# Top-32 attention with a gated product: the split of the next key part moved from the end of a slot to behind the guard

## The chip, the cores and the metric

The kernel runs on one core of one Trainium2 chip. The metric is the device time of one execution in microseconds, as the median of several runs. Every time below is in microseconds (us) unless marked ns.

## The reference, cut to what matters

```python
# q, k, v: batch 4, heads 8, seq 576, head_dim 64; tokens 2304, d_model 512, d_ff 1536
scores = q @ k.T / 8                                # 576x576 for each of 32 heads
kth    = np.partition(scores, -32)[..., -32:-31]    # the 32nd largest of each row
scores = np.where(scores >= kth, scores, -1e9)
attn   = softmax(scores)
x      = (attn @ v) put back to tokens x 512
out    = ((x @ w_a) * (x @ w_b)) @ w_out            # the gated product
```

## The kernel before, in words

**Units and slots.** Attention is cut into 72 units. A unit is a block of 128 query rows of a pair of heads (or the 64 rows left over at the end of two pairs). The program of each engine is written by hand as a loop over slots; in slot s VectorE (DVE) finds the top 32 of unit s, TensorE (PE) makes the scores of unit s+1, ScalarE (ACT) and GpSimd (POOL) finish the softmax of unit s-1, and PE multiplies the probabilities of unit s-2 by v. There are 72 such slots for DVE, and two more for the rest to drain.

**DVE in a slot.** Three times it finds eight maxima for both halves (L887) and takes them out (L904), then finds the last eight, and then writes `keep`, a 0 or -3e38 for each score, with two `tensor_scalar` instructions (`below`, L919). In the middle of the slot stands `invert(s-1)` (L914), the reciprocal of the row sums of the unit before, which waits for ACT's guard.

**The way from keep to invert.** POOL adds `keep` to the scores (`masked`, L810, one per half), ACT takes the exponentials (`exps`, L655) and adds 1e-9 to the sums (`guard`, L663), and DVE inverts. Then ACT multiplies (`normalise`, L670), PE transposes the probabilities (L484), ACT copies them (`copy_probs_t`, L678), and PE multiplies by v (`probs_v`, L501).

**Three-part products.** All large products are made of high and low parts (a float32 value rounded to a shorter type, and the rest), so everything is first split. For the gated product: steps `a` and `b` (12 matmuls each, L536) and `o` (6 matmuls, L551), 4 or 5 of them in a slot from slot 9 on. Between them ACT copies the two products (`copy_ab`, L694), POOL multiplies them (L816), ACT rounds (`hidden_hi`, L699), and POOL subtracts for the low part (L820); `o` needs the last.

In an even slot the steps are o, a, b, o, a; in an odd one b, o, a, b. So in an even slot POOL's multiplication stands behind the two `masked` and `shifts`, and ACT waits for it with `hidden_hi` between the first copy of scores and the first `normalise`. In an odd slot ACT's `copy_ab` of the first b stands between the two exponentials, and `hidden_hi` near the end of the slot.

**Keys.** The keys of a pair of heads come in two parts, a (5 blocks, buffer k_rows_a) and b (4 blocks, k_rows_b); there are 32 parts n in all. A part is loaded (SyncE, `load_k`), split by ACT (`split_k`, a cast, L610) and POOL (`split_k`, the subtraction, L794), transposed by PE (`k_transposes`, L420, which waits for POOL's klo_ready and, as it is placed, for ACT's copy of the queries), and copied by ACT (`copy_k`, L619). `PREP_SLOT[n]` is the slot in which part n is transposed. Parts 4 to 7 are for slots 0 and 1; the others stand in three stretches, which the text calls A (parts 8 to 15, slots 13 to 19), B (16 to 23, slots 30 to 37) and C (24 to 31, slots 47 to 53), mostly one part in a slot.

`split_early(n)` is true where the buffer of part n has been free for two slots; such a part is split one slot before its own, the others in their own:

```python
def split_early(n):
    return n >= 2 * KB and PREP_SLOT[n - 2] <= PREP_SLOT[n] - 2
```

It is true for all parts from 8 on but 11, 12, 27 and 28.

**Weights.** In slots 0 to 9 ACT (L604) and POOL (L789) also split the 36 chunks of the weights, which come through a ring of three buffers (`load_w`, L331): a chunk is loaded when POOL has subtracted the one three before.

Of the kernel before, what the change touches and what calls it, by code (L numbers as in the profile page):

```python
# [6 lines left out]
def topk_attention_gated_product(nc, q, k, v, w_parts, xs, out):  # L7
# [72 lines left out]
    for b in range(1, BATCHES):  # L80
        late = NU
        slots = []
        for p in range(KB - 1, -1, -1):
            n = b * KB + p - KPAIRS
# [9 lines left out]
    def preps_at(s):  # L94
        return [n for n in range(NPREPS) if PREP_SLOT[n] == s]

    def split_early(n):

        return n >= 2 * KB and PREP_SLOT[n - 2] <= PREP_SLOT[n] - 2
# [46 lines left out]
    with ExitStack() as ctx:  # L146
# [111 lines left out]
        def wait(eng, s, value):  # L258
            if value > 0:
                eng.wait_ge(s, value)  # L260

        def unit(u):
            return 0 <= u < NU
# [9 lines left out]
        for g in range(GROUPS):  # L273
            pieces = []
            for t in range(GT):
                tokens = TOKEN_OF[g * G + t * P:g * G + (t + 1) * P]
                at = 0
                while at < P:
                    n = 1
# [319 lines left out]
        def _(act):  # L599
# [6 lines left out]
            def split_k(n):  # L606
                part = n % 2
                act.wait_ge(ld_k[part], 16 * (n // 2 + 1) * (3 - 2 * part))
                rows = k_rows[part]
                A.copy(rows[:, :, 0, :].bitcast(fp32r), rows[:, :, 1, :]).then_inc(khi_ready, 1)  # L610
# [38 lines left out]
            def exps(u, j):  # L649
                if not unit(u):  # L650
                    return
                row = scores[:, u % ROWS, j, 0:S]
                act.wait_ge(mask_done, 2 * u + j + 1)
                act.wait_ge(shift_ready, u + 1)
                A.activation(row, row, ACT.Exp, bias=neg_max[:, u % 2, j:j + 1], scale=SCALE,  # L655
                             accum_out=sums[:, u % 2, j:j + 1]).then_inc(e_ready, 1)
# [87 lines left out]
            for s in range(FIRST, LAST):  # L744
                mine = preps_at(s)
                exps(s - 1, 0)
                between(s, 0)
                exps(s - 1, 1)
                guard(s - 1)
                for n in mine:  # L750
                    if not split_early(n):
                        split_k(n)
                x_out(s - 2, x_hi, pv_done, xhi_done)
                copy_q(s + 2, 0)
                copy_scores(s + 1, 0)
                between(s, 1)
                normalise(s - 1, 0)
                x_out(s - 2, x_lo, xsub_done, xlo_done)
                copy_q(s + 2, 1)
                copy_scores(s + 1, 1)  # L760
                if mine:
                    copy_k(mine[0])
                normalise(s - 1, 1)
                for n in preps_at(s + 1):
                    if split_early(n):
                        split_k(n)
                between(s, 2)
                if len(mine) > 1:
                    copy_k(mine[1])
                copy_probs_t(s - 1, 0)  # L770
                between(s, 3)
                copy_probs_t(s - 1, 1)
                between(s, 4)
# [3 lines left out]
        @block.gpsimd  # L777
        def _(pool):
            V = nc.gpsimd

            def split_lo(c):
                pool.wait_ge(w_hi_done, c + 1)
                if c < LOW:
                    to = w_lo[:, c, :]
                else:
                    n = c - LOW
                    wait(pool, st_wo[n % RING], 16 * (n // RING))
                    to = wo_lo[:, n % RING, :]
                V.tensor_tensor(to, stage[:, c % STAGES, :], w_hi[:, c, :], ALU.subtract).then_inc(w_lo_done, 1)  # L789

            def split_k(n):
                pool.wait_ge(khi_ready, n + 1)
                rows = k_rows[n % 2]
                V.tensor_tensor(rows[:, :, 1, :], rows[:, :, 1, :], rows[:, :, 0, :], ALU.subtract  # L794
                                ).then_inc(klo_ready, 1)

            def shifts(u):
                if not unit(u):
                    return
                pool.wait_ge(max_ready, 2 * u + 2)  # L800
                wait(pool, e_ready, 2 * (u - 2) + 2)
                V.tensor_scalar(neg_max[:, u % 2, :], best[:, u % 2, :, 0], -SCALE, None, ALU.mult
                                ).then_inc(shift_ready, 1)

            def masked(u, j):
                if not unit(u):
                    return
                row = scores[:, u % ROWS, j, 0:S]
                pool.wait_ge(keep_ready[j], u + 1)
                V.tensor_tensor(row, row, keep[:, j, :], ALU.add).then_inc(mask_done, 1)  # L810

            def after_step(n):
                F = n // 3
                if n % 3 == 2 and F < NFS:
                    pool.wait_ge(ab_copied, F + 1)
                    V.tensor_tensor(ab[:, F % 2, 0, :], ab[:, F % 2, 0, :], ab[:, F % 2, 1, :], ALU.mult  # L816
                                    ).then_inc(h_ready, 1)
                if n % 3 == 0 and 1 <= F <= NFS:
                    wait(pool, h_hi_ready, F)
                    V.tensor_tensor(h_lo[:, (F - 1) % 2, :], ab[:, (F - 1) % 2, 0, :], h_hi[:, (F - 1) % 2, :],  # L820
                                    ALU.subtract).then_inc(h_lo_ready, 1)

            def between(s, part):
                for n in steps_of(s)[part]:
                    after_step(n)

            def splits(s, part):
                for c in w_of(s, part):
                    split_lo(c)

            V.memset(ident[:], 0.0).then_inc(s_ident, 1)
            pool.wait_ge(s_ident, 1)
            V.affine_select(out=ident[:], in_=ident[:], compare_op=ALU.not_equal, fill=1.0, base=0,
                            pattern=[[-1, P]], channel_multiplier=1).then_inc(s_ident, 1)
            for n in range(2, 4):
                split_k(n)
            for s in range(FIRST, LAST):
                masked(s - 1, 0)
                masked(s - 1, 1)
                shifts(s)  # L840
                between(s - 1, 4)
                splits(s - 1, 3)
                between(s, 0)
                splits(s, 0)
                for n in preps_at(s):
                    if not split_early(n):
                        split_k(n)
                between(s, 1)
                splits(s, 1)
                for n in preps_at(s + 1):  # L850
                    if split_early(n):
                        split_k(n)
                between(s, 2)
                splits(s, 2)
                between(s, 3)
            between(LAST - 1, 4)
            for n in range(N_SLOTTED, len(STEPS)):
                after_step(n)
# [110 lines left out]
```

## Time and profile before

| | |
|---|---|
| runs | 875.44 median of 3 (873.91 to 876.31) |
| the profiled execution | 875.8, its span 874.0 |
| PE busy / weight loads | 814.9 (93%) / 734.0 (84%) |
| DVE busy | 780.9 (89%) |
| ACT busy | 623.4 (71%) |
| POOL busy | 455.5 (52%) |
| chain that ended last | DVE 51%, PE 31%, issue 10% |

The profile is one execution. Busy time is given as a share of the span. The chain is followed back from the last instruction to whatever released each step. DVE works until about 802 us; then PE does the rest of the gated product alone.

### The profile page before, as it was taken

The page shows a single profiled execution, that of the slowest core. Times are in us where ns is not written, and L with a number is a line of the kernel's source. Part 1 is how long each engine was busy: PE and PEld are TensorE (multiplying, and loading weights), DVE is VectorE, ACT ScalarE, POOL GpSimd, SP SyncE. Part 2 cuts the span into 40 slices and gives each one's busy share as a digit, 9 for nine tenths or more (in the row PEclk, how much of TensorE's full clock was granted, in tenths as well). Part 3 has the DMA queues.
Part 4 walks back from the last instruction along what each step waited for, and adds up shares of the span by engine and source line. Part 5 has one row for each costly group of instructions (what it writes and reads, how often), then busy time and mean ns, then how long its engine had stood idle before and what let it go on. Part 6 is the DMA issues. An engine that isn't in the chain of part 4 may idle for free.

```text
span 874.0 us, 19133 instructions
## 1 busy us (share of the span) xinstructions
PE 814.9 (93%) x6576; PEld 734.0 (84%) x6576; DVE 780.9 (89%) x1663; ACT 623.4 (71%) x1416; POOL 455.5 (52%) x504
## 2 busy tenths in 40 slices
PE   6666679999999999999999999999999999999997
PEld 4455568889899998898899999898999998898996
DVE  7899999998999999999999999999999999995000
ACT  5787777777877777778777777787777777775222
POOL 2677754555544455555554455655445445544332
PEclk9966689999999999999999999999999999999999
DMA  4635552222522232224422322233323222311332
GB/s 124 152 110 164 194 164 56 75 75 75 147 80 68 73 97 74 73 80 128 107 77 73 91 68 74 73 106 89 95 74 103 68 68 68 91 55 56 109 91 85
DMA packets 133520, 81.48 MB, mean 93 GB/s; under 512 B 82736, under 2 KB 110384, under 8 KB 133424
## 3 DMA queue, kind: packets, MB, share of 16 engines
q1 hardware_dynamic: 132880, 80.12, 33.0%
q8 instruction: 54, 0.88, 0.4%
q14 instruction: 42, 0.34, 0.1%
q10 hardware_dynamic: 544, 0.13, 0.1%
HBM read 70.78 MB, written 9.44 MB: 92 GB/s over the span
## 4 chain that ended last, share of the span: by engine, by line
DVE 51%; PE 31%; issue 10%; ACT 4%; POOL 2%; DMA 1%; SPq 0%; ACTq 0%
DVE work L904 25%; DVE best L887 20%; PE ps L536 12%; PE ps L551 6%; DVE keep L919 6%; PE ps L462 3%; PE ps L501 3%; PE ps L484 2%; PE ps L420 2%; POOL scores L810 2%; PE ps L434 1%; ACT scores L670 1%; ACT q_t L635 1%; DMA k_rows_b<-in_k 1%; PE ps L442 0%
## 5 line engine op out<-in xcount | busy, mean ns | idle before, releaser
L887 DVE MAX8 best<-work 128x8 f32<-128x576 f32 x432 | 304.7, 747 | 0.0
L536 PE MATMUL ps<-x_hi,w_hi 128*128 128x256 f32 x864 | 251.4, 291 | 0.9 <-ACT x_lo L688 0.9
L810 POOL TENSOR_TENSOR scores<-scores,keep 128x576 f32<-128x576 f32 x144 | 214.7, 1510 | 58.5 <-DVE keep L919 58.5
L536 PE MATMUL ps<-x_lo,w_hi 128*128 128x256 f32 x864 | 243.2, 281 | 0.0
L904 DVE MATCH_REPLACE8 work<-best,work 128x576 f32<-128x576 f32 x288 | 212.8, 743 | 0.0
L536 PE MATMUL ps<-x_hi,w_lo 128*128 128x256 f32 x648 | 182.4, 281 | 0.0
L536 PEld LDWEIGHTS ps<-x_hi,w_hi 128*128 128x128 f32 x864 | 163.0, 189 | 2.2 <-ACT x_lo L688 1.4
L820 POOL TENSOR_TENSOR h_lo<-ab,h_hi 128x256 fp32r<-128x256 f32 x108 | 81.0, 750 | 158.5 <-ACT h_hi L699 158.5
L536 PEld LDWEIGHTS ps<-x_lo,w_hi 128*128 128x128 f32 x864 | 163.2, 189 | 0.5
L655 ACT ACTIVATE scores<-scores,neg_max 128x576 f32<-128x576 f32 x144 | 111.9, 778 | 68.0 <-POOL scores L810 67.2
L462 PE MATMUL ps<-k_t,q_t 128*128 128x288 f32 x632 | 121.2, 320 | 4.9 <-ACT scores L643 4.9
L678 ACT COPY probs_t<-ps 128x512 f32<-128x512 f32 (+1 forms) x144 | 93.4, 649 | 42.2 <-PE ps L484 42.1
L536 PEld LDWEIGHTS ps<-x_hi,w_lo 128*128 128x128 f32 x648 | 122.0, 188 | 0.0
L816 POOL TENSOR_TENSOR ab<-ab 128x256 f32<-128x256 f32 x108 | 80.2, 743 | 75.7 <-ACT ab L694 75.6
L484 PE MATMUL ps<-ident,scores 128*128 128x128 f32 x648 | 100.3, 284 | 20.2 <-ACT probs_t L678 12.8
L670 ACT ACTIVATE scores<-scores,inverse 128x576 f32<-128x576 f32 x144 | 113.5, 788 | 3.1 <-DVE inverse L914 2.1
L694 ACT COPY ab<-ps 128x512 f32<-128x512 f32 x108 | 63.4, 587 | 68.6 <-PE ps L536 67.9
L501 PE MATMUL ps<-probs_t,v_rows 128*64 128x128 f32 (+1 forms) x1600 | 103.7, 282 | 9.1 <-ACT probs_t L678 9.1
L501 PEld LDWEIGHTS ps<-probs_t,v_rows 128*64 128x64 f32 x1600 | 85.8, 145 | 28.1 <-ACT probs_t L678 12.4
L643 ACT COPY scores<-ps 128x576 f32<-128x576 f32 x142 | 92.4, 651 | 18.9 <-PE ps L462 16.6
L904 DVE MATCH_REPLACE8 work<-best,scores 128x576 f32<-128x576 f32 x144 | 105.8, 742 | 0.0
L887 DVE MAX8 best<-scores 128x8 f32<-128x576 f32 x144 | 101.8, 747 | 3.3 <-ACT scores L647 3.3
(56 smaller groups left out, 1294.4 us busy)
## 6 DMA issues: line engine op xcount, KB each, us to landing
wo_lo<-x_scratch SPq DMA_DIRECT2D x108, 256.0 KB, 2.7
wb_lo<-x_scratch SPq DMA_DIRECT2D x108, 128.0 KB, 2.2
stage<-in_w SPq DMA_DIRECT2D x36, 256.0 KB, 3.0
q_rows<-in_q SPq DMA_DIRECT2D x142, 64.0 KB, 2.3
x_scratch<-wo_lo SPq DMA_DIRECT2D x18, 256.0 KB, 2.8
v_rows<-in_v SPq DMA_DIRECT2D x32, 128.0 KB, 2.4
out<-stage SPq DMA_DIRECT2D x15, 256.0 KB, 2.7
k_rows_a<-in_k SPq DMA_DIRECT2D x16, 128.0 KB, 2.3
```

The source lines that it names most:

```text
L462: last = mm(ps_s[:, j, :], weights, k_t[:, (b * KB + p) % KPAIRS, at:at + HALF], start=(i == 0), stop=(i == len(terms) - 1))
L484: last = tr(ps_t[:, at - a:at - a + P], row_of(u)[:, at:at + P], ident[:])
L501: last = mm(ps_x[h * D:(h + 1) * D, i * w:(i + 1) * w], v_rows[:, p, block, h * D:(h + 1) * D], probs_t[:, at:at + w], start=(i == 0 and c ...
L536: last = mm(ps_ab[:, which, :], w, x[:, g % 2, kb, :], start=(kb == 0 and i == 0), stop=(kb == KB - 1 and i == 2))
L643: A.copy(scores[:, u % ROWS, :, half * HALF:(half + 1) * HALF], ps_s[:]).then_inc(s_ready, 1)
L655: A.activation(row, row, ACT.Exp, bias=neg_max[:, u % 2, j:j + 1], scale=SCALE, accum_out=sums[:, u % 2, j:j + 1]).then_inc(e_ready, 1)
L670: A.mul(row, row, inverse[:, u % 2, j:j + 1]).then_inc(p_ready, 1)
L678: A.copy(probs_t[:, a:z], ps_t[:, 0:z - a]).then_inc(pt_ready, 1)
L810: V.tensor_tensor(row, row, keep[:, j, :], ALU.add).then_inc(mask_done, 1)
L820: V.tensor_tensor(h_lo[:, (F - 1) % 2, :], ab[:, (F - 1) % 2, 0, :], h_hi[:, (F - 1) % 2, :], ALU.subtract).then_inc(h_lo_ready, 1)
L887: ins = V.max(best[:, u % 2, j, 8 * r:8 * r + 8], src)
L904: V.match_replace(out=work[:, j, :], in_to_replace=best[:, u % 2, j, 8 * r:8 * r + 8], in_values=src, imm_value=NEG).then_inc(chain, 1)
```

## The change

It moves one call of `split_k` in ACT's program and one in POOL's. On ACT the early parts (those of the next slot's `k_transposes`) are cast right behind the guard, ahead of the first copy of the slot, and not behind the second `normalise`. On POOL all subtractions of a slot stand right behind `shifts`, ahead of the slot's steps and weight chunks. Nothing else changes: the same instructions run, and the programs of PE, DVE and SyncE are the same.

```diff
--- before.py
+++ after.py
@@ -747,9 +747,8 @@
                 between(s, 0)
                 exps(s - 1, 1)
                 guard(s - 1)
-                for n in mine:
-                    if not split_early(n):
-                        split_k(n)
+                for n in [n for n in mine if not split_early(n)] + [n for n in preps_at(s + 1) if split_early(n)]:
+                    split_k(n)
                 x_out(s - 2, x_hi, pv_done, xhi_done)
                 copy_q(s + 2, 0)
                 copy_scores(s + 1, 0)
@@ -761,9 +760,6 @@
                 if mine:
                     copy_k(mine[0])
                 normalise(s - 1, 1)
-                for n in preps_at(s + 1):
-                    if split_early(n):
-                        split_k(n)
                 between(s, 2)
                 if len(mine) > 1:
                     copy_k(mine[1])
@@ -839,17 +835,13 @@
                 masked(s - 1, 1)
                 shifts(s)
                 between(s - 1, 4)
+                for n in [n for n in preps_at(s) if not split_early(n)] + [n for n in preps_at(s + 1) if split_early(n)]:
+                    split_k(n)
                 splits(s - 1, 3)
                 between(s, 0)
                 splits(s, 0)
-                for n in preps_at(s):
-                    if not split_early(n):
-                        split_k(n)
                 between(s, 1)
                 splits(s, 1)
-                for n in preps_at(s + 1):
-                    if split_early(n):
-                        split_k(n)
                 between(s, 2)
                 splits(s, 2)
                 between(s, 3)
```

The first place is POOL in slots 31 and 32 (stretch B): L794 is the subtraction of a key part, L816 the multiplication, L820 the low part, L810 the two `masked`, L802 `shifts`. Before:

```order
L810 TENSOR_TENSOR scores<-scores,keep 128x576 x2
L802 TENSOR_SCALAR neg_max<-best 128x2
L820 TENSOR_TENSOR h_lo<-ab,h_hi 128x256
L816 TENSOR_TENSOR ab<-ab 128x256
L794 TENSOR_TENSOR k_rows_a<-k_rows_a 128x5x64
L820 TENSOR_TENSOR h_lo<-ab,h_hi 128x256
L810 TENSOR_TENSOR scores<-scores,keep 128x576 x2
L802 TENSOR_SCALAR neg_max<-best 128x2
L816 TENSOR_TENSOR ab<-ab 128x256
L820 TENSOR_TENSOR h_lo<-ab,h_hi 128x256
L794 TENSOR_TENSOR k_rows_b<-k_rows_b 128x4x64
L816 TENSOR_TENSOR ab<-ab 128x256
```

And in the changed kernel (whose lines have smaller numbers by 4: L790 is the key part, L812 the multiplication, L816 the low part):

```order
L806 TENSOR_TENSOR scores<-scores,keep 128x576 x2
L798 TENSOR_SCALAR neg_max<-best 128x2
L816 TENSOR_TENSOR h_lo<-ab,h_hi 128x256
L790 TENSOR_TENSOR k_rows_a<-k_rows_a 128x5x64
L812 TENSOR_TENSOR ab<-ab 128x256
L816 TENSOR_TENSOR h_lo<-ab,h_hi 128x256
L806 TENSOR_TENSOR scores<-scores,keep 128x576 x2
L798 TENSOR_SCALAR neg_max<-best 128x2
L790 TENSOR_TENSOR k_rows_b<-k_rows_b 128x4x64
L812 TENSOR_TENSOR ab<-ab 128x256
L816 TENSOR_TENSOR h_lo<-ab,h_hi 128x256
L812 TENSOR_TENSOR ab<-ab 128x256
```

The odd slot's part has moved ahead of the multiplication and is no longer next to the last low part; the even slot's has moved from between the low part and the second multiplication to ahead of the first one.

The second place is ACT in an even slot of the same stretch, from the second exponential to the copies of the probabilities (L663 guard, L688 x, L635 queries, L643 scores, L699 `hidden_hi`, L670 `normalise`, L619 `copy_k`). Before:

```order
L663 ACTIVATE sums_eps<-sums 128x2
L688 CAST x_hi<-ps 128x128
L635 CAST q_t<-ps 128x2x128
L643 COPY scores<-ps 128x2x288
L699 CAST h_hi<-ab 128x256
L670 ACTIVATE scores<-scores,inverse 128x576
L688 CAST x_lo<-ps 128x128
L635 CAST q_t<-ps 128x2x128
L643 COPY scores<-ps 128x2x288
L619 CAST k_t<-ps 128x640
L670 ACTIVATE scores<-scores,inverse 128x576
L610 CAST k_rows_b<-k_rows_b 128x4x64
```

And in the changed kernel:

```order
L663 ACTIVATE sums_eps<-sums 128x2
L610 CAST k_rows_b<-k_rows_b 128x4x64
L688 CAST x_hi<-ps 128x128
L635 CAST q_t<-ps 128x2x128
L643 COPY scores<-ps 128x2x288
L699 CAST h_hi<-ab 128x256
L670 ACTIVATE scores<-scores,inverse 128x576
L688 CAST x_lo<-ps 128x128
L635 CAST q_t<-ps 128x2x128
L643 COPY scores<-ps 128x2x288
L619 CAST k_t<-ps 128x640
L670 ACTIVATE scores<-scores,inverse 128x576
```

The cast has moved from behind the second `normalise` to behind the guard; all else keeps its order.

## Rows read from the trace of the kernel before

**Rows 1.** The page: busy time of each engine, and the chain that ended last
```profile
PE 814.9 (93%) x6576; PEld 734.0 (84%) x6576; DVE 780.9 (89%) x1663; ACT 623.4 (71%) x1416; POOL 455.5 (52%) x504
DVE 51%; PE 31%; issue 10%; ACT 4%; POOL 2%; DMA 1%; SPq 0%; ACTq 0%
```
**Rows 2.** Waits of the whole span: engine, line, what for; us in total, times, longest
```profile
POOL k_rows_a L794 <- ACT k_rows_a L610: 56.3, 15, 9.6
...
DVE inverse L914 <- ACT sums_eps L663: 15.0, 11, 3.8
```
**Rows 3.** Timeline of DVE, slots 33 to 39: start us, us, engine, line, tiles
```profile
385.98 1.76 DVE L919 TENSOR_SCALAR keep<-scores,best 128x576 f32<-128x576 f32 x2
...
392.48 0.15 DVE L914 RECIPROCAL inverse<-sums_eps 128x2 f32<-128x2 f32 x1
...
397.37 1.34 DVE L919 TENSOR_SCALAR keep<-scores,best 128x576 f32<-128x576 f32 x2
...
403.45 0.15 DVE L914 RECIPROCAL inverse<-sums_eps 128x2 f32<-128x2 f32 x1
...
436.53 0.15 DVE L914 RECIPROCAL inverse<-sums_eps 128x2 f32<-128x2 f32 x1
...
441.42 0.93 DVE L919 TENSOR_SCALAR keep<-scores,best 128x576 f32<-128x576 f32 x2
...
447.09 0.15 DVE L914 RECIPROCAL inverse<-sums_eps 128x2 f32<-128x2 f32 x1
```
**Rows 4.** Timeline of POOL, slots 33 and 34, with the idle time before each
```profile
385.64 0.88 POOL L794 TENSOR_TENSOR k_rows_a<-k_rows_a 128x320 f32<-128x320 f32 x1 [5.05 <-ACT k_rows_a L610]
386.48 0.95 POOL L820 TENSOR_TENSOR h_lo<-ab,h_hi 128x256 fp32r<-128x256 f32 x1
...
390.55 0.76 POOL L816 TENSOR_TENSOR ab<-ab 128x256 f32<-128x256 f32 x1
...
396.53 0.74 POOL L794 TENSOR_TENSOR k_rows_b<-k_rows_b 128x256 f32<-128x256 f32 x1 [2.88 <-ACT k_rows_b L610]
397.22 0.74 POOL L816 TENSOR_TENSOR ab<-ab 128x256 f32<-128x256 f32 x1
```
**Rows 5.** Timeline of ACT, slot 34
```profile
391.35 0.20 ACT L663 ACTIVATE sums_eps<-sums 128x2 f32<-128x2 f32 x1
391.46 0.25 ACT L688 CAST x_hi<-ps 128x128 fp32r<-128x128 f32 x1
...
392.40 0.43 ACT L699 CAST h_hi<-ab 128x256 fp32r<-128x256 f32 x1
...
396.06 0.39 ACT L610 CAST k_rows_b<-k_rows_b 128x256 fp32r<-128x256 f32 x1
396.35 0.58 ACT L694 COPY ab<-ps 128x512 f32<-128x512 f32 x1
```
**Rows 6.** Timeline of PE, slots 34 to 36, with the idle time before each
```profile
393.99 0.76 PE L420 MATMUL ps<-ident,k_rows_a 128*128 128x128 f32 x5 [0.52 <-ACT q_t L635]
...
401.33 1.31 PE L501 MATMUL ps<-probs_t,v_rows 128*64 128x128 f32 x20
...
411.44 1.31 PE L501 MATMUL ps<-probs_t,v_rows 128*64 128x128 f32 x20
```
**Rows 7.** Timelines of PE and DVE: the longest stalls of invert in A and C
```profile
205.45 1.31 PE L501 MATMUL ps<-probs_t,v_rows 128*64 128x128 f32 x20
207.17 0.17 DVE L914 RECIPROCAL inverse<-sums_eps 128x2 f32<-128x2 f32 x1 [2.45 <-ACT sums_eps L663]
623.24 0.17 DVE L914 RECIPROCAL inverse<-sums_eps 128x2 f32<-128x2 f32 x1 [1.80 <-ACT sums_eps L663]
```
**Rows 8.** Timelines of slots 1 and 2: POOL, SyncE's queue and DVE
```profile
27.11 0.86 POOL L794 TENSOR_TENSOR k_rows_a<-k_rows_a 128x320 f32<-128x320 f32 x1 [0.19 <-ACT k_rows_a L610]
25.70 0.35 SPq L331 DMA_DIRECT2D stage<-in_w  x1
40.02 0.17 DVE L914 RECIPROCAL inverse<-sums_eps 128x2 f32<-128x2 f32 x1 [2.75 <-ACT sums_eps L663]
```

## The prediction

> **What bounds the kernel now.** I read the page first. DVE and PE are both nearly full, and the chain that ended last lies for 51% on DVE and 31% on PE [rows 1]: DVE sets the pace of the slots, and when it is done PE works through the rest alone. The steps of the gated product are dealt out by slot, so the lone part at the end stays as long as it is. The change can only move the time at which DVE ends its slots.
>
> Next the timeline of DVE, from one invert to the next. Where no key part is prepared a slot takes 10.56 us (447.09 less 436.53, rows 3), DVE is never idle, and its two keeps take 0.93 together [rows 3]. In the stretches with key parts the slots are longer: 10.97 for slot 34 (403.45 less 392.48, rows 3), 11.39 for slot 33 before it (10.56 and the 0.83 of the next sentences). DVE is not idle there either. What has grown is the keep: 1.76 in slot 33 and 1.34 in slot 34 [rows 3], 0.83 and 0.41 more than 0.93. POOL's timeline shows why: in slot 33 POOL starts the subtraction of the key part 0.34 ahead of the keep and its low part right behind it, and in slot 34 the multiplication 0.15 ahead [rows 4]. In slot 38, at 441.42, nothing of POOL's stands beside the keep. So the late cast on ACT (POOL waits 56.3 us for the a parts alone, rows 2) pushes POOL's work onto the one DVE instruction that gives way to it. SBUF — State Buffer, in the Trainium skill (section "Who interferes with whom"), has the reason: a tensor_scalar of DVE can need the ports that it shares with GpSimd, and whoever starts first holds them for its whole instruction. By that rule a low part of 0.73 that starts with the keep costs 0.73, where I take 0.48 below; the forecast would be about 1.5 us later.
>
> The second thing is how near PE is. In slots 34 and 35 it goes from the key transposes at 393.99 to the product with v at 401.33, 7.34 later, and through slot 35 in 10.11 (411.44 less 401.33), with one wait of 0.52 ahead of the key transposes, for ACT's copy of the queries [rows 6]. PE's own work for such a pair of slots is about 21.84 (the pair's 22.36 less 0.52), while DVE free of collisions would need 21.12 (22.36 is 21.12 and the two losses, 0.83 and 0.41). When PE falls behind, DVE pays at the invert of an odd slot, since ACT's copy of the first b product stands between the two exponentials: in slot 17 the invert waited 2.45 and started 1.72 behind PE's product with v [rows 7]. These stalls make up the 15.0 us of the waits [rows 2]. In slot 35 the distance was 2.12 (rows 3, 6), so 0.4 us of room is all that the stretch B has.
>
> **The change, part by part.** *Same work.* Every part is cast and subtracted in the same slot as before; nothing is added, and SyncE's program is the same. The cast takes 0.29 of ACT's time (396.06 to 396.35, rows 5) wherever it stands, so ACT's total is the same.
>
> *Odd slots.* The cast goes from the end of the slot to behind the guard, where ACT has room: its copies there wait for PE. POOL's subtraction is done long before its multiplication is asked for. What is left near the keep is the low part. Without the key part it could start at about 385.6 in slot 33, where the key part stood [rows 4], 0.38 ahead of the keep: a cost of some 0.15 and not 0.83. That holds while PE keeps its distance of 2.12; if this falls to 1.72, the low part, which follows PE by way of ACT, lands on the start of the keep. Its cost is then between 0.41 (the multiplication of slot 34, 0.15 ahead) and 0.83 (two instructions) [rows 3, 4]; I take 0.48, near the single one.
>
> *Even slots.* Here lies the loss. POOL used to do its multiplication right behind shifts, at 390.55 in slot 34 [rows 4], and ACT took it up with hidden_hi at 392.40, without waiting [rows 5]. Now POOL first waits for the cast, which cannot start before the guard is out. Counted from the guard at 391.35: the cast starts 0.11 later (where the copy of x starts, rows 5), POOL's subtraction 0.47 behind the cast (396.06 to 396.53, rows 4, 5), the multiplication 0.69 behind that (396.53 to 397.22, rows 4), and ends 0.74 later. That is 393.36, so hidden_hi starts at 393.39 and not at 392.40: 0.99 later, of which 0.29 is the cast and 0.70 a wait of ACT for POOL that was not there. With an a part (0.88 for the subtraction) it is 1.15. All of ACT behind it moves: the first normalise, and the copy of the queries for which PE's key transposes already waited 0.52 [rows 6]. They start at 395.0, 2.50 behind the invert and not 1.51 (rows 3, 6). PE stands idle for some 1.5.
>
> *The sum for stretch B.* I go from invert to invert. The invert of an odd slot is the later of two times: the even one plus 10.56 plus 0.48 (the second multiplication of the even slot follows ACT and now starts about 0.2 behind the start of the keep, as dear as 0.41 to 0.5); and PE's way, 2.50 + 7.34 + 1.72 = 11.56 behind the even invert. PE's way wins. The invert of the next even slot follows 10.56 + 0.48 = 11.04 later. The pair takes 22.60, against 22.36 now: 0.24 lost a pair. On top comes the room that is used up once: the first odd invert (slot 31) is 0.59 later than now (11.56 against 10.97), and in slot 37, the last, the low part costs 0.48 and not 0.15. Over slots 30 to 37, with three full pairs between, 0.59 + 3 x 0.24 + 0.33 = 1.64, say 1.65 us.
>
> *Stretches A and C.* PE is already the bound in parts of these, so idle time of PE adds in full. In the slot before each stretch (12 and 46, both even, with a split and no transposes) PE is held up 0.5 by the late queries and probabilities, since it still has one step between. In slot 14 another 0.4; in slots 16 and 50 two parts stand behind the guard and ahead of the multiplication, 0.5 more; slots 18 and 52 add 0.2. Against this stand the collisions saved in 13 and 47, already taken off. I get 1.6 for A and 1.15 for C. Bounds: nothing, if PE's waits fall into stalls of DVE that exist anyway (2.45 and 1.80, rows 7), and 3.0 each if every even slot adds its 0.99.
>
> *Start.* In slot 1 two weight subtractions stood ahead of the key parts and now stand behind them. The next weight load was issued at 25.70, when the first was done; it now waits until POOL's two key parts (27.11, rows 8) and that subtraction are over, at about 29.9. ACT then casts that chunk some 0.4 late, on the way to an invert that already waits 2.75 [rows 8]. Bounds 0 and 1.0; I take 0.4.
>
> *Loads.* The cast moves towards its load. The load of an early part is issued in the slot before the one in which it is now cast, so half a slot, some 5 us, lies between; I charge nothing. Only parts 13 and 29 are nearer, and a late one would cost some tenths.
>
> Together 1.65 + 1.6 + 1.15 + 0.4 = 4.8 us. The profiled execution took 875.8 and would take 880.6; the median of the runs is 875.44, so I forecast 880.2.
>
> **Rivals.** *The collisions decide (faster).* If the multiplication of even slots is not held up (ACT's wait is short because cast and subtraction overlap more than I read), PE waits no more than now, each pair of B falls from 22.36 to PE's own 21.84, four pairs give 2.1, and A and C some 0.5 each: 872.4. For it speaks the size of the losses: four pairs of 1.24 [rows 3] are 5.0 us in B alone. Against it: PE's room of 0.4 a pair, and the order of POOL, which is strict. It decides where the extra wait of the even slot is under 0.4. The rule of the skill named above, followed by itself (keep GpSimd off DVE's ports), gives this side. Chance 0.15.
>
> *Half and half.* If the low part in odd slots clears the keep (by 0.4 us earlier or 0.5 later than I place it), the 0.48 falls out of the pair: 22.12, B costs nothing, A 1.2, C 0.8, start 0.2 to 0.4: 877.6. Chance 0.20.
>
> *It ripples.* If the loser waits out the whole instruction, and the two double slots hold PE up for a full subtraction more, 1.5 and 1.5 are added: 883.2. Chance 0.10.
>
> **How the numbers follow.** The forecast has 0.55; by itself it spans 878.5 to 882.5. The range of 874.5 to 884.0 takes in the half-and-half case and the rippling one and leaves out most of the fast one. A measurement of this kernel can tell about 0.3% (2.6 us) from no change, so 872.8 to 878.1 is no change. Slower: the forecast but 0.04, the rippling 0.10, and 0.07 of the half-and-half, 0.68. Same: 0.04, 0.13 and 0.03 of the fast one, 0.20. Faster: 0.12.
>
> **What the profile after would show.** In the waits, ACT's hidden_hi waits for POOL's multiplication by 0.7 and more in the even slots 12 to 18, 30 to 36 and 46 to 52, where it does not in slot 34 now. PE's wait for the queries ahead of the key transposes grows from 0.52 to about 1.5. DVE's stalls at odd inverts appear in slots 31, 33, 35 and 37, about 0.5 each. POOL's waits for the cast of the a parts shrink from 56.3 to about 30. Keeps with two POOL instructions beside them (1.76) are gone, and single ones (1.3 to 1.4) remain. If instead the even slots show no wait for the multiplication, or if DVE's slots in B fall under 11.0, I am wrong.

## The result, and the profile after

The changed kernel takes 881.96 us (median of 4 runs, 880.66 to 882.50) beside 875.38 for the kernel before (4 runs): a ratio of 1.0075, 95% interval 1.0057 to 1.0092. It is slower by 6.6 us, on the side that was forecast and 1.8 us beyond the forecast of 880.2. The profiled execution took 882.14, its span 880.2 against 874.0.

The page of the changed kernel, busy time and the chain that ended last:

```profile
PE 822.9 (93%) x6576; PEld 740.5 (84%) x6576; DVE 774.2 (88%) x1663; ACT 625.5 (71%) x1416; POOL 456.4 (52%) x504
...
DVE 40%; PE 35%; issue 11%; POOL 6%; ACT 6%; DMA 2%; SPq 0%; ACTq 0%; POOLq 0%
```

DVE's busy time has fallen from 780.9 to 774.2 although it runs the same instructions, and its share of the chain from 51% to 40% [rows 1]; POOL's has grown from 2% to 6%, ACT's from 4% to 6%, PE's from 31% to 35%. The waits say what came in exchange (engine, line, what it waited for; us in total, times, longest):

```profile
POOL k_rows_a L790 <- ACT k_rows_a L610: 37.6, 15, 9.6
DVE inverse L906 <- ACT sums_eps L663: 27.9, 20, 3.8
...
ACT h_hi L699 <- POOL ab L812: 16.2, 22, 0.9
...
PE ps L420 <- ACT q_t L635: 6.6, 8, 1.3
```

DVE waits 27.9 us for the guard and not 15.0 [rows 2]. That is 12.9 more, less 6.7 of busy time saved: 6.2, the whole growth of the span. ACT's wait for the multiplication (`hidden_hi`) was 9.4 in 11 places before. The saving is in one group, the two keeps of a slot (144 instructions, 82.5 us before):

```profile
L911 DVE TENSOR_SCALAR keep<-scores,best 128x576 f32<-128x576 f32 x144 | 75.0, 563 | 0.0
```

So the change does two things, as the prediction had it. It shortens the keeps, by 7.5 us in all, and it makes DVE pay more than that at its inverts. The timeline of ACT in slot 34 of the changed kernel shows the first link:

```profile
394.53 0.20 ACT L663 ACTIVATE sums_eps<-sums 128x2 f32<-128x2 f32 x1
394.64 0.39 ACT L610 CAST k_rows_b<-k_rows_b 128x256 fp32r<-128x256 f32 x1
...
396.58 0.41 ACT L699 CAST h_hi<-ab 128x256 fp32r<-128x256 f32 x1 [0.57 <-POOL ab L812]
...
397.72 0.37 ACT L635 CAST q_t<-ps 128x256 fp32r<-128x256 f32 x1
```

and POOL's and PE's timelines the second, with DVE's inverts of slots 34 and 35:

```profile
395.12 0.74 POOL L790 TENSOR_TENSOR k_rows_b<-k_rows_b 128x256 f32<-128x256 f32 x1 [1.33 <-ACT k_rows_b L610]
395.81 0.74 POOL L812 TENSOR_TENSOR ab<-ab 128x256 f32<-128x256 f32 x1
...
398.15 0.77 PE L420 MATMUL ps<-ident,k_rows_a 128*128 128x128 f32 x5 [0.76 <-ACT q_t L635]
405.49 1.31 PE L501 MATMUL ps<-probs_t,v_rows 128*64 128x128 f32 x20
...
395.67 0.15 DVE L906 RECIPROCAL inverse<-sums_eps 128x2 f32<-128x2 f32 x1
400.56 0.93 DVE L911 TENSOR_SCALAR keep<-scores,best 128x576 f32<-128x576 f32 x2
407.21 0.17 DVE L906 RECIPROCAL inverse<-sums_eps 128x2 f32<-128x2 f32 x1 [0.90 <-ACT sums_eps L663]
```

The guard starts at 394.53, the cast 0.11 later, POOL's subtraction at 395.12, its multiplication at 395.81, and ACT's hidden_hi at 396.58, after a wait of 0.57 that was not there in slot 34 before [rows 5]. The queries are copied at 397.72, and the key transposes start 2.48 behind the invert (398.15 and 395.67); before it was 1.51 [rows 3, 6], and the forecast said 2.50. The product with v comes 7.34 later (405.49) and the next invert 1.72 behind that, after a stall of 0.90.

I went through the inverts of the whole trace, as in the prediction, and take for each stretch how much more the changed kernel needs than the one before (the time of the invert at the end of the stretch less the one at its start, in both):

| | forecast | trace |
|---|---|---|
| start, to slot 12 | +0.4 | -0.36 |
| A, slots 12 to 29 | +1.6 | +1.61 |
| B, slots 29 to 46 | +1.65 | +3.09 |
| C, slots 46 to 57 | +1.15 | +2.00 |
| slot 57 to the last invert | 0 | 0.00 |

Behind the last invert PE works alone, 72.07 us before and 71.93 now. In B a pair of slots takes 22.60 (slots 33 and 34, 35 and 36), as forecast. All of the miss in B is in slot 30: the invert of slot 31 is 2.05 later than it should be by slot 29, where 0.59 was forecast. There the timeline shows something new:

```profile
351.46 1.33 PE L420 MATMUL ps<-ident,k_rows_a 128*128 128x128 f32 x5 [1.26 <-ACT q_t L635]
...
360.29 1.31 PE L501 MATMUL ps<-probs_t,v_rows 128*64 128x128 f32 x20
...
362.01 0.17 DVE L906 RECIPROCAL inverse<-sums_eps 128x2 f32<-128x2 f32 x1 [2.37 <-ACT sums_eps L663]
```

PE waited 1.26 for the queries and then took 1.33 for the five transposes that took 0.76 elsewhere [rows 6], and 8.83 up to the product with v where it needs 7.34. The windows around it (stretch, us, busy time and instructions of PE, of its weight loads, of DVE, ACT and POOL, then the granted clock of TensorE, DMA share, GB/s):

```profile
345.00:350.00 5.00, 4.75 (x44) 4.04 (x42) 5.00 (x13) 3.32 (x10) 3.53 (x5) 1.00 0.35 79
350.00:351.40 1.40, 0.19 (x2) 0.00 (x0) 1.40 (x4) 1.40 (x5) 0.73 (x1) 0.98 0.00 0
351.40:354.00 2.60, 2.54 (x12) 2.54 (x13) 2.60 (x6) 1.72 (x4) 0.00 (x0) 0.50 0.00 0
354.00:355.00 1.00, 1.00 (x8) 1.00 (x7) 1.00 (x3) 0.19 (x1) 0.00 (x0) 0.62 0.00 0
355.00:360.00 5.00, 5.00 (x40) 4.70 (x39) 4.65 (x10) 2.84 (x6) 4.16 (x5) 1.00 0.45 113
```

The granted clock falls from 1.00 to 0.50, the lower of the two levels (1.2 and not 2.4 GHz), after a stretch of 1.40 in which PE was busy for 0.19, and stays there for 3.4 us. A matmul of the gated product (L536) takes 0.41 in it and 0.28 behind it. Whether that is the missing 1.46 (2.05 less 0.59) was a question for a run.

### The profile page after: what moved, and what is told of

Read it like the earlier page. It is cut to its first block, busy times and chain, and to the rows that moved or that the text cites. A ratio compares the mean times of both kernels' runs of the same rounds, so it can differ in the third digit from the quotient of the medians.

```text
span 880.2 us, 19133 instructions
## 1 busy us (share of the span) xinstructions
PE 822.9 (93%) x6576; PEld 740.5 (84%) x6576; DVE 774.2 (88%) x1663; ACT 625.5 (71%) x1416; POOL 456.4 (52%) x504
## 4 chain that ended last, share of the span: by engine, by line
DVE 40%; PE 35%; issue 11%; POOL 6%; ACT 6%; DMA 2%; SPq 0%; ACTq 0%; POOLq 0%
DVE work L896 20%; DVE best L879 16%; PE ps L536 14%; PE ps L551 7%; DVE keep L911 5%; PE ps L462 3%; PE ps L501 3%; POOL scores L806 3%; PE ps L484 3%; PE ps L420 2%; ACT scores L670 1%; PE ps L434 1%; POOL w_lo L785 1%; ACT scores L655 1%; POOL ab L812 1%
## 5 line engine op out<-in xcount | busy, mean ns | idle before, releaser
L536 PE MATMUL ps<-x_hi,w_hi 128*128 128x256 f32 x864 | 252.6, 292 | 0.4 <-ACT x_lo L688 0.4
L536 PE MATMUL ps<-x_lo,w_hi 128*128 128x256 f32 x864 | 244.4, 283 | 0.0
L536 PE MATMUL ps<-x_hi,w_lo 128*128 128x256 f32 x648 | 183.4, 283 | 0.0
L816 POOL TENSOR_TENSOR h_lo<-ab,h_hi 128x256 fp32r<-128x256 f32 x108 | 82.5, 764 | 171.2 <-ACT h_hi L699 171.2
L536 PEld LDWEIGHTS ps<-x_hi,w_hi 128*128 128x128 f32 x864 | 164.2, 190 | 1.8 <-ACT x_lo L688 1.0
L536 PEld LDWEIGHTS ps<-x_lo,w_hi 128*128 128x128 f32 x864 | 164.6, 190 | 0.5
L812 POOL TENSOR_TENSOR ab<-ab 128x256 f32<-128x256 f32 x108 | 81.6, 756 | 115.5 <-ACT ab L694 115.5
L462 PE MATMUL ps<-k_t,q_t 128*128 128x288 f32 x632 | 123.8, 325 | 4.1 <-ACT scores L643 4.1
L536 PEld LDWEIGHTS ps<-x_hi,w_lo 128*128 128x128 f32 x648 | 123.1, 190 | 0.0
L484 PE MATMUL ps<-ident,scores 128*128 128x128 f32 x648 | 102.8, 289 | 17.5 <-ACT probs_t L678 11.6
L670 ACT ACTIVATE scores<-scores,inverse 128x576 f32<-128x576 f32 x144 | 113.3, 787 | 2.5 <-DVE inverse L906 1.3
L643 ACT COPY scores<-ps 128x576 f32<-128x576 f32 x142 | 92.2, 649 | 19.2 <-PE ps L462 17.2
```

Of the source, the lines that this page charges most:

```text
L462: last = mm(ps_s[:, j, :], weights, k_t[:, (b * KB + p) % KPAIRS, at:at + HALF], start=(i == 0), stop=(i == len(terms) - 1))
L484: last = tr(ps_t[:, at - a:at - a + P], row_of(u)[:, at:at + P], ident[:])
L536: last = mm(ps_ab[:, which, :], w, x[:, g % 2, kb, :], start=(kb == 0 and i == 0), stop=(kb == KB - 1 and i == 2))
L643: A.copy(scores[:, u % ROWS, :, half * HALF:(half + 1) * HALF], ps_s[:]).then_inc(s_ready, 1)
L670: A.mul(row, row, inverse[:, u % 2, j:j + 1]).then_inc(p_ready, 1)
```

## The experiments

The theory: in even slots POOL's multiplication stands behind the subtraction of a key part, which stands behind ACT's cast, which stands behind the guard; ACT's hidden_hi and all behind it come late, PE waits and then lets DVE wait at the odd invert. The rivals: it is the place of the cast on ACT that does the harm; or it is the parts of slots 16 and 50, or the start; or the order matters little and PE is the bound in any case.

In all edits `late` and `early` stand for the lists of parts of this slot and the next that the change uses. Three kernels undo the change on one engine or in half of the slots.

**ScalarE's part alone** (POOL as before the change):

```diff
                 shifts(s)
                 between(s - 1, 4)
-                for n in late + early: split_k(n)
                 splits(s - 1, 3)
                 between(s, 0)
                 splits(s, 0)
+                for n in late: split_k(n)
                 between(s, 1)
                 splits(s, 1)
+                for n in early: split_k(n)
                 between(s, 2)
```

> ScalarE's casts stand behind the guard as in the change; GpSimd's subtractions stay where they were before the change. Theory 1 (GpSimd's order does the harm: the multiplication of an even slot waits behind the subtraction): hidden_hi no longer waits 0.5 to 0.9 in even slots, the queries in slot 34 are late by the cast's 0.29 alone, no keep has a key part beside it. A pair of slots in stretch B takes 21.4 to 22.0 and not 22.6; the whole is 872 to 874.5 us, faster than before. Theory 2 (the cast's place on ScalarE does the harm, since it delays everything behind the guard): nearly all the loss of 6.5 us stays, 880 to 882. Theory 3 (what is lost is room of TensorE, whichever way it goes): about 875 to 877.

Measured: 874.46 us (10 runs, 872.44 to 875.92) beside 875.59 for the kernel before, 0.9988 (0.9977 to 0.9999). Nearly all of the loss is gone with POOL's order alone, so theory 2 falls as an account of the 6.6 us. By the inverts B takes 0.77 less than before the change and A 0.45 less; two slots of B take 21.99 to 22.01 instead of 22.36. The range given held.

**The change in even slots alone**, with `s % 2 == 0` as a condition on both engines and the old places otherwise:

```diff
-                for n in late + early: split_k(n)
+                for n in late + early:
+                    if s % 2 == 0: split_k(n)
...
```

> The change in even slots alone, odd slots as before. Theory 1: all of the loss is there, and the collision of two GpSimd instructions with the keep in odd slots (0.83) comes back on top where DVE is the bound: 881 to 885. If the loss came from odd slots: 875 or less.

Measured: 885.96 us (4 runs), 1.0120 of before (1.0099 to 1.0140): worse than the whole change by 4 us. The harm is in the even slots, and more of it than expected (881 to 885), 5.67 in B alone. The timelines of slot 34 show why (ACT, DVE, PE):

```profile
397.74 0.20 ACT L663 ACTIVATE sums_eps<-sums 128x2 f32<-128x2 f32 x1
398.19 0.15 DVE L916 RECIPROCAL inverse<-sums_eps 128x2 f32<-128x2 f32 x1
401.35 0.76 PE L420 MATMUL ps<-ident,k_rows_a 128*128 128x128 f32 x5 [1.30 <-ACT q_t L635]
```

Two instructions of POOL beside the keep of the odd slot (1.55 long in slot 33) make the masks late, so the guard of the even slot starts 0.45 ahead of its invert where in the changed kernel it is 1.14. Cast, subtraction and multiplication now hang on the guard, so the key transposes start 3.16 behind the invert and not 2.48, and each pair of B costs 1.06 more than before the change.

**The change in odd slots alone:**

```diff
-                for n in late + early: split_k(n)
+                for n in late + early:
+                    if s % 2 == 1: split_k(n)
...
```

> The change in odd slots alone, even slots as before. Theory 1: no loss, and the odd slots' keeps fall from 1.76 to 1.1 or less, since TensorE keeps its distance of 2.1 from the invert: stretch B gains 0.5 to 0.7 for each of four pairs, the whole is 872.5 to 874.5. Theory 2: the odd slots lose too, 876 to 878.

Measured: 871.97 us (5 runs, 871.45 to 873.82), 0.9961 of before (0.9945 to 0.9977): faster, by 3.6 us against the runs beside it. Half of the change is a gain, and the other half more than eats it. The keeps and inverts of slots 33 to 35:

```profile
385.39 1.09 DVE L921 TENSOR_SCALAR keep<-scores,best 128x576 f32<-128x576 f32 x2
391.23 0.15 DVE L916 RECIPROCAL inverse<-sums_eps 128x2 f32<-128x2 f32 x1
396.12 1.44 DVE L921 TENSOR_SCALAR keep<-scores,best 128x576 f32<-128x576 f32 x2
402.30 0.15 DVE L916 RECIPROCAL inverse<-sums_eps 128x2 f32<-128x2 f32 x1
```

The keep of slot 33 has fallen from 1.76 to 1.09 [rows 3]: a lone low part that begins ahead of the keep, 0.16 dearer than a free one, as the forecast had it for odd slots in which PE keeps its distance. The median lies 0.5 below the range given; slots 33 and 34 took 21.80 by the inverts (380.50 to 402.30), so PE's own 21.84 a pair was reached: in this pair neither PE nor DVE has any idle time.

**One pair of instructions swapped.** The changed kernel, ACT untouched, and in even slots POOL does the multiplication ahead of the key part:

```diff
-                for n in late + early: split_k(n)
+                for n in late + early:
+                    if s % 2 == 1: split_k(n)
                 splits(s - 1, 3)
                 between(s, 0)
                 splits(s, 0)
+                for n in late + early:
+                    if s % 2 == 0: split_k(n)
```

> The changed kernel with one pair of GpSimd's instructions swapped back in even slots: the multiplication first, then the subtraction of the key part, then the low part. ScalarE's order is that of the change. Theory 1 (what costs is the multiplication behind the subtraction): hidden_hi no longer waits in even slots, the loss of 6.5 us is gone and the collisions stay saved, 872 to 874.5, as e1_act_only. If the place of the subtraction ahead of the low part, or of the cast, were what costs: 877 or more.

Measured: 874.39 us (10 runs, 872.54 to 875.66), 0.9990 of before (0.9978 to 1.0001). This is the nearest thing to a proof: one swap in even slots takes back 7.6 of the changed kernel's 881.96. Its stalls of DVE and its waits for the multiplication:

```profile
DVE inverse L908 <- ACT sums_eps L663: 17.5, 13, 3.8
...
ACT h_hi L699 <- POOL ab L812: 9.4, 11, 0.9
```

show that ACT waits for the multiplication 9.4 in 11 places (16.2 in 22 with the change), exactly as in the kernel before and in the first of these kernels. Both this and the first kernel end near 874.4, and both have the cast behind the guard in even slots.

**The late parts alone** (POOL's subtractions of parts 4 to 7, 11, 12, 27 and 28 moved ahead, all else as before):

```diff
                 between(s - 1, 4)
+                for n in late: split_k(n)
                 splits(s - 1, 3)
                 between(s, 0)
                 splits(s, 0)
-                for n in late: split_k(n)
                 between(s, 1)
```

> Of the change only GpSimd's subtractions of parts 4 to 7, 11, 12, 27 and 28 are moved ahead; the early parts are as before. Theory 1: in slots 16 and 50 the multiplication then ends about 2.2 us behind the guard, still ahead of TensorE, on which ScalarE waits there (2.4): nothing. In slot 1 the next weight load starts 3 to 4 us later, which the forecast put at 0.4. The whole: 875 to 876.5. If the late parts carried the loss (the two double slots and the start): 877 or more.

Measured: 876.41 us (8 runs, 875.66 to 877.25) beside 875.30, 1.0018 (1.0006 to 1.0031). By the inverts A and B are unchanged to 0.01, slot 50 costs 0.3 more, and the rest of the trace's difference, 1.0, comes from slots 1 to 9. So the late parts carry about 1 us (by the interval 0.5 to 2.7), and not the 6.6.

**The clock.** The changed kernel, and in slot 30 alone PE does the step b ahead of the key transposes:

```diff
                 qk(s + 1, 1)
+                if s == 30: steps(todo[2])
                 if mine:
                     wait(pe, qt_ready, min(s + 3, NU))
                     k_transposes(mine[0])
-                steps(todo[2])
+                if s != 30: steps(todo[2])
```

> The changed kernel, and in slot 30 alone TensorE does its step b ahead of the key transposes, so that it has work while the queries are late. In the trace of the changed kernel TensorE idles 1.26 us there, its granted clock then stands at 0.50 for 3.4 us, and the invert of slot 31 is late by 2.05 where 0.6 was forecast. Theory A (the drop of the clock is the 1.45 that the forecast lacked): the clock stays at 1.00 through slot 30, TensorE's next product with v comes 1.5 to 2.3 us earlier, and all behind it: 879.7 to 880.7. Theory B (the clock costs nothing, and the slot is long for another reason): at most the idle time of about 0.5 is saved, 881.3 to 882.

Measured: 879.93 us (4 runs, 877.89 to 880.83), 1.0056 (1.0036 to 1.0077), 2.0 below the changed kernel and in the range of theory A. By the times of the runs alone this is not certain, since the two intervals against the kernel before overlap (1.0036 to 1.0077, and 1.0057 to 1.0092); the traces have to carry it. The windows over the same slot (it lies 1 us earlier here):

```profile
344.00:349.00 5.00, 4.74 (x44) 4.05 (x44) 5.00 (x14) 3.22 (x9) 3.67 (x5) 1.00 0.33 76
349.00:350.50 1.50, 1.50 (x14) 1.50 (x14) 1.50 (x5) 1.42 (x5) 0.79 (x2) 1.00 0.03 10
350.50:353.00 2.50, 1.67 (x14) 1.38 (x13) 2.50 (x5) 2.18 (x5) 0.00 (x0) 1.00 0.31 83
353.00:354.00 1.00, 1.00 (x6) 0.80 (x5) 1.00 (x3) 0.77 (x2) 0.64 (x1) 1.00 0.39 85
354.00:359.00 5.00, 5.00 (x53) 4.62 (x52) 5.00 (x11) 3.14 (x7) 4.03 (x5) 1.00 0.18 56
```

The granted clock stays at 1.00, although PE is idle for 0.83 of the 2.50 us from 350.50 on, between the key transposes and those of the probabilities, which by the program wait for ACT's copy of the keys. The invert of slot 31 is 0.16 later than it should be by slot 29, and B as a whole costs 1.22. So the slow clock of one slot was worth some 1.5 us, and the order of PE there another 0.4. That edit moved a step as well, so this split is an estimate: 1.46 is what the forecast lacked, and 3.09 less 1.22 is 1.87.

A second place in the same traces gives the same price. Around the last invert PE idles for about 1.75 in every kernel, and then does the same work alone. In six of the nine traces the granted clock then falls to 0.50 for about 3.4 us, and from the last invert to the end they take 71.9 to 72.2 us; in the other three (ACT's part alone, odd slots alone, this one) it stays at 1.00 and they take 70.4 to 70.6:

```profile
808.44 0.33 PE L512 MATMUL ps<-x_hi,neg_ident 128*128 128x128 f32 x1 [1.75 <-ACT x_hi L688]
...
805.69 0.33 PE L512 MATMUL ps<-x_hi,neg_ident 128*128 128x128 f32 x1 [1.72 <-ACT x_hi L691]
```

The first row is the changed kernel, whose clock falls there, the second this one, whose clock does not. So of the 4.1 us between the two profiled spans (880.2 and 876.1) 1.35 lie there and not in slot 30. Whether the clock falls in slot 30 in every run of the changed kernel its one trace cannot tell.

**A better place for the cast.** On ACT the odd slots are as in the change; in even slots ACT casts behind its second copy of scores, where it waits for PE's key transposes in any case; POOL as before the change:

```diff
                 copy_scores(s + 1, 1)
+                for n in early:
+                    if s % 2 == 0: split_k(n)
                 if mine:
                     copy_k(mine[0])
```

> Odd slots: the cast behind the guard. Even slots: the cast behind the second copy of scores, where ScalarE waits 0.3 for TensorE's key transposes. GpSimd's subtractions as before the change. By theory 1 with the keep as the thing to clear: the queries are not late (2.5 becomes 1.5 behind the invert), the subtraction is over 2 us before the keep in even slots and in odd ones, so both collisions go and TensorE loses nothing. A pair in B takes 21.3 to 21.9; the whole is 871 to 874, at or below e1_act_only. If the collisions were not worth their 0.4 and 0.8, because TensorE is the bound anyway: 874.5 to 876.

Measured: 872.63 us (6 runs, 870.72 to 873.14), 0.9964 of before (0.9951 to 0.9978), 3.0 us faster than the runs beside it. DVE's timeline, slots 34 and 35, and POOL's part of slot 34:

```profile
389.79 0.15 DVE L912 RECIPROCAL inverse<-sums_eps 128x2 f32<-128x2 f32 x1
394.68 1.09 DVE L917 TENSOR_SCALAR keep<-scores,best 128x576 f32<-128x576 f32 x2
400.51 0.15 DVE L912 RECIPROCAL inverse<-sums_eps 128x2 f32<-128x2 f32 x1
405.40 1.44 DVE L917 TENSOR_SCALAR keep<-scores,best 128x576 f32<-128x576 f32 x2
...
392.49 0.74 POOL L794 TENSOR_TENSOR k_rows_b<-k_rows_b 128x256 f32<-128x256 f32 x1 [1.44 <-ACT k_rows_b L610]
394.28 0.74 POOL L816 TENSOR_TENSOR ab<-ab 128x256 f32<-128x256 f32 x1 [1.05 <-ACT ab L694]
```

The key part is over 1.45 us before the keep of slot 34, and slots 34 and 35 take 21.80 together. But it is no faster than the odd-slots kernel: their intervals overlap, and by the inverts both save 2.9 us between slots 12 and 57 (0.91, 1.67 and 0.31 here; 0.90, 1.69 and 0.32 there). Both collisions were expected to go, and they did not. The even keep has fallen to 1.09, but the odd one is 1.44, since POOL's low part starts at 405.36, 0.04 ahead of it; in the odd-slots kernel it is the other way round (1.09 odd, 1.44 even, that of slot 34). Either way a pair is DVE's 21.12 and 0.16 and 0.51, which is 21.79, and PE, too, is busy without a gap. So in B both engines are full at 21.80 a pair. That PE's own work fills the pair speaks for PE as the one that sets it; a kernel with both keeps free was not run.

| by the inverts, against the kernel before | A | B | C | sum |
|---|---|---|---|---|
| the change | +1.61 | +3.09 | +2.00 | +6.70 |
| even slots alone | +2.93 | +5.67 | +3.23 | +11.83 |
| odd slots alone | -0.90 | -1.69 | -0.32 | -2.91 |
| ACT's part alone | -0.45 | -0.77 | +0.23 | -0.99 |
| even slots swapped on POOL | -0.49 | -0.78 | -0.15 | -1.42 |
| cast behind the scores | -0.91 | -1.67 | -0.31 | -2.89 |
| slot 30 with b first | +1.60 | +1.22 | +1.94 | +4.76 |
| late parts alone | 0.00 | -0.01 | +0.32 | +0.31 |

## Why the prediction was right, and where it missed

**The direction and the mechanism** were right. Each link stands in the trace of the changed kernel: cast 0.11 behind the guard, subtraction 0.48 behind the cast, multiplication 0.69 behind that; transposes 2.48 behind the invert (2.50 forecast), product with v 7.34 later, invert 1.72 later still, pair 22.60. The swap of two instructions on POOL and the two halves by parity show that this chain is what costs; the cast's place by itself is worth little beside it (ACT's part alone is still no slower than the kernel before).

**ACT's new wait** was forecast at 0.70 for a b part and is 0.57. Multiplication to hidden_hi took 0.77 as forecast, but hidden_hi starts 2.05 behind the guard (394.53 to 396.58) where I had 2.04. So POOL's end, which sets it, was right, and only the moment at which ACT comes to it was 0.13 later than I had it. The sum was not touched.

**PE's idle time** was put at "some 1.5" ahead of the transposes. It is 0.76 in slot 34 and 1.26 in slot 30. I took PE's arrival from the kernel before; in the steady state PE itself comes 0.7 later with respect to the invert (its product with v of slot 34 starts 2.67 ahead of it and not 3.40), so it waits less. Only in slot 30, the first of the stretch, does it come as early as before (4.13, and 4.15 before). The period was right, because it was reckoned by the chain of waits and not by idle time.

**Other readings of the prediction.** The stalls at odd inverts were put at about 0.5 each and are 0.90 (slots 33, 35 and 37) and 2.37 (slot 31), because the even keep did not take the 0.48 that it was given and DVE arrives earlier. POOL's waits for the casts of the a parts fell to 37.6 and not to about 30. The stalls of odd slots do not "make up" the 15.0 us of before: 3.75 of it lie in slots 1 to 4 and 3.82 in slot 72, so only about half of it lies in the key stretches. And the terms given for C, 0.5, 0.5 and 0.2, add up to 1.2 and not 1.15. None of these moves the forecast by more than 0.05.

**Stretch B, +1.65 forecast, +3.09 measured.** The step that failed is "the first odd invert (slot 31) is 0.59 later than now". It is 2.05 later: PE's 7.34 from the transposes to the product with v holds at the full clock, and here it took 8.83. I had seen a wait of some 1.5 coming and did not ask what it would do to the clock. Nor could its length have told: in the even-slots kernel a fall followed a wait of 1.28 in slot 30 and none a wait of 1.30 in slot 32.

**Stretch C, +1.15 forecast, +2.00 measured.** The first part (slots 46 to 49) cost 0.8 and not 0.5, and the double slot 50 1.04 and not 0.5: ACT's wait there is 0.93. Why the first part cost more was not traced. I had reckoned slot 50 by slot 16, in which PE is itself later with its queries; in slot 16 of the changed kernel the wait is 0.48. The term was right in kind and half its size. Stretch A came out at 1.61 for 1.6, in part by luck: up to the invert of slot 16 it lost 1.20 where I had 0.9, and its double slot then cost 0.24 and not 0.5.

**The total** is nearer than its terms, and that is luck too: the three stretches cost 6.70 where the sum has 4.40, while the start came out at -0.36 and not at +0.4 in this trace.

**The keeps.** Odd ones in B cost 0.49 more than free ones (1.42), where I took 0.48. Even ones cost nothing: the keep of slot 34 is 0.93, where I had added 0.48 to it. The multiplication starts at 401.04, 0.48 behind the keep, and now it is POOL that is held up, 1.05 for an instruction that takes 0.74 elsewhere:

```profile
401.04 1.05 POOL L812 TENSOR_TENSOR ab<-ab 128x256 f32<-128x256 f32 x1 [3.23 <-ACT ab L694]
...
412.11 1.10 POOL L816 TENSOR_TENSOR h_lo<-ab,h_hi 128x256 fp32r<-128x256 f32 x1 [2.92 <-ACT h_hi L699]
412.11 1.42 DVE L911 TENSOR_SCALAR keep<-scores,best 128x576 f32<-128x576 f32 x2
```

SBUF — State Buffer in the Trainium skill (section "Who interferes with whom") says that GpSimd and a DVE instruction in a two-port mode, which `tensor_scalar` can enter, share a pair of ports, and that the first to issue has them for its whole instruction while the other stands still. On who pays, the trace agrees where one is clearly first. On the size it does not: a POOL that stood still to the end of the keep at 401.49 would show 1.19 (0.45 and 0.74), not 1.05, and the low part of slot 35, which starts with the keep, costs the keep 0.49 and is itself 0.37 longer, where the prediction's reading of the rule gave 0.73 on the keep alone. The even size did not matter here, as PE's way set the odd invert.

**The start, +0.4 forecast.** The weight load that was issued at 25.70 is issued at 29.54 (29.9 forecast):

```profile
29.54 0.35 SPq L331 DMA_DIRECT2D stage<-in_w  x1
...
36.60 0.62 ACT L604 CAST w_hi<-stage 128x512 fp32r<-128x512 f32 x1 [1.50 <-DMA stage<-in_w]
```

and ACT waits 1.50 for a later one, but the invert of slot 2 is only 0.10 later, and that of slot 12 is 0.36 earlier. By slot 12 the three kernels whose slots 0 and 1 are those of before lie at -0.55 to -0.21 beside it, the others at -1.16 to +1.00. So no run shows the 0.4, and what the change does to the start, within about 1 us either way, is not settled. The clock does not explain it: over the first 139 us the mean granted clock was 0.82 before and 0.64 in the changed kernel, whose DVE was no later.

**The rivals.** "The collisions decide" was worked out at 872.4 for the case in which the multiplication is not held up. With the swap it is not, and the time is 874.4: the cast alone, at the head of an even slot, still moves the queries by its 0.29, and ACT's part alone is 1.9 us slower in the stretches than the cast behind the scores. With that out of the way too the 872.4 is met by 872.63 and 871.97. "Half and half" (877.6) did not come: odd slots kept their 0.49. "It ripples" (883.2) was nearest in time, for another reason than its own. Of its two terms of 1.5, the loser that waits out the whole instruction did not come (0.49 a keep), and the double slots, which it puts at 2.5 together, cost 0.24 and 1.04; the slow clock of slot 30 and the dearer start of C did the rest.

## What to carry to other kernels

Before an instruction is moved ahead on an engine that works in order, look at what it waits for and at what then stands behind it: here it was not the 0.7 us of POOL's subtraction that cost, but its wait for ACT, which the multiplication behind it inherited. Where a slot comes in two kinds, cost the move for each kind: the same edit was worth 3 us in odd slots and cost more than twice that in even ones. And when a move makes TensorE wait, read the granted clock behind the wait, since work at the lower clock can cost more than the wait.

## What the runs showed of the hardware

- An idle spell of TensorE of 1.26 us (0.19 busy in 1.40, just after a stretch of 5.00 with 4.75 busy) was followed by 3.4 us at a granted clock of 0.50. The length of the spell does not decide it. The even-slots kernel shows the same fall behind 1.28 in its slot 30, and none behind 1.40, 1.28, 1.30 and 1.29 in its slots 14, 18, 32 and 52; behind the 1.72 to 1.76 at the end six traces of nine show a fall. Three waits with no fall behind them, slot 50 of the changed kernel and slots 14 and 32 of the even-slots kernel:

```profile
574.64 0.77 PE L420 MATMUL ps<-ident,k_rows_a 128*128 128x128 f32 x5 [1.00 <-ACT q_t L635]
...
174.42 0.66 PE L420 MATMUL ps<-ident,k_rows_b 128*128 128x128 f32 x4 [1.40 <-ACT q_t L635]
...
377.92 0.76 PE L420 MATMUL ps<-ident,k_rows_a 128*128 128x128 f32 x5 [1.30 <-ACT q_t L635]
```

  The transposes behind them ran at their usual 0.66 and 0.77. What else decides, the runs do not tell. A fall costs about 1.5 us where the work waits for TensorE (slot 30; the end, 71.9 to 72.2 and 70.4 to 70.6), and nothing visible where it does not (the start).
- A keep of two tensor_scalar instructions (0.93) and a GpSimd tensor_tensor (0.74): started together they took 1.42 and 1.10 (slots 33 and 35 of the changed kernel), so both are longer; with GpSimd 0.48 later 0.93 and 1.05; with GpSimd two instructions deep and 0.34 ahead 1.76 [rows 3, 4]. The cost lies mostly on whichever comes second, and it changes sides within half a microsecond.
